# Split operands of a later step laid in attention's room and brought in during its last blocks

**Trace summary.** The page is one execution under the profiler, slowest core; times in us unless marked ns, Lnnn a source line. Parts: engine busy times, 40 slices in busy tenths (PEclk is TensorE's granted clock), DMA queues, the critical chain, the costliest instruction groups (busy, mean ns, idle before and its releaser), DMA issues.

```text
span 1115.2 us, 18294 instructions
## 1 busy us (share of the span) xinstructions
PE 1057.3 (95%) x6504; PEld 988.0 (89%) x6504; DVE 824.0 (74%) x1543; ACT 609.3 (55%) x1120; POOL 513.5 (46%) x595
## 2 busy tenths in 40 slices
PE   4888899999999999998999999989999998999998
PEld 4766799999999999998899999978898988899897
DVE  4999978787878787537795747889584798867561
ACT  4888876868676776434462516445251634534240
POOL 3566755655545563364570504357050536514050
PEclk9999999999999999999999999999999999999999
DMA  4447453436344532363225042422303033331302
GB/s 119 118 134 195 124 129 117 117 98 164 91 116 105 148 94 75 92 171 109 81 67 167 5 122 68 135 81 67 113 1 109 25 123 103 95 125 29 113 1 86
DMA packets 117228, 112.44 MB, mean 101 GB/s; under 512 B 28673, under 2 KB 100497, under 8 KB 117137
## 3 DMA queue, kind: packets, MB, share of 16 engines
q1 hardware_dynamic: 116832, 110.97, 35.1%
q10 hardware_dynamic: 304, 0.30, 0.1%
HBM read 78.12 MB, written 33.10 MB: 100 GB/s over the span
## 4 chain that ended last, share of the span: by engine, by line
PE 70%; DVE 14%; issue 5%; ACT 5%; POOL 2%; DMA 2%; SPq 1%; ACTq 0%; DVEq 0%; POOLq 0%
PE score L836 10%; PE score L797 8%; PE score L718 8%; PE mm L756 6%; PE mm L797 6%; PE tr L733 6%; PE mm L763 6%; PE mm L747 6%; PE tr L836 5%; PE tr L797 3%; PE score L834 3%; DVE prob L939 2%; DVE unit_raw L1008 2%; PE tr L834 1%; PE mm L834 1%
## 5 line engine op out<-in xcount | busy, mean ns | idle before, releaser
L1530 POOL TENSOR_TENSOR gd_lo<-act_ring,gd_hi 128x384 fp32r<-128x384 f32 x144 | 155.8, 1103 | 278.0 <-ACT gd_hi L1319 271.0
L1218 ACT ACTIVATE pt_hi<-tr 128x640 fp32r<-128x640 f32 x144 | 101.7, 706 | 98.7 <-PE tr L733 98.2
L931 DVE TENSOR_REDUCE neg_max<-score 128x1 f32<-128x576 f32 x144 | 108.4, 753 | 27.5 <-PE score L718 23.9
L718 PE MATMUL score<-k_hi,q_sp 128*128 128x288 f32 x320 | 98.3, 323 | 28.9 <-DVE prob L939 20.0
L957 DVE TENSOR_TENSOR pt_lo<-tr,pt_hi 128x640 fp32r<-128x640 f32 x144 | 118.3, 821 | 10.0 <-ACT pt_hi L1218 9.0
L1474 POOL TENSOR_SCALAR thresh<-neg_max,tau_abs 128x1 f32<-128x1 f32 x144 | 42.0, 292 | 178.9 <-DVE neg_max L931 178.3
L939 DVE SCALAR_TENSOR_TENSOR prob<-score,thresh,prob 128x576 f32<-128x576 f32 x144 | 116.3, 808 | 0.0
L733 PE MATMUL tr<-ident,prob 128*128 128x128 f32 x720 | 105.6, 278 | 7.9 <-issue 5.8
L1213 ACT ACTIVATE prob<-score,neg_max 128x576 f32<-128x576 f32 x144 | 106.5, 739 | 7.7 <-DVE neg_max L931 7.4
L733 PEld LDWEIGHTS tr<-ident,prob 128*128 128x128 f32 x720 | 83.5, 143 | 18.5 <-issue 17.5
L718 PEld LDWEIGHTS score<-k_hi,q_sp 128*128 128x128 f32 x320 | 62.3, 195 | 40.6 <-DVE prob L939 30.4
(11 more groups left out here) (171 smaller groups left out, 3231.7 us busy)
## 6 DMA issues: line engine op xcount, KB each, us to landing
pair_raw<-x_t_scratch SPq DMA_DIRECT2D x72, 192.0 KB, 3.2
q_raw<-in_qT SPq DMA_DIRECT2D x64, 144.0 KB, 2.8
k_raw<-in_kT SPq DMA_DIRECT2D x62, 144.0 KB, 2.9
unit_raw<-in_w_in SPq DMA_DIRECT2D x48, 128.0 KB, 2.7
unit_raw<-in_w_out SPq DMA_DIRECT2D x48, 128.0 KB, 2.3
o_parts_scratch<-o_t SPq DMA_DIRECT2D x32, 160.0 KB, 1.8
x_t_scratch<-x_raw SPq DMA_DIRECT2D x8, 576.0 KB, 3.4
part_t_scratch<-y_out SPq DMA_DIRECT2D x8, 576.0 KB, 3.3
```

The costliest lines, as they stand in the source:

```text
L718: m = pe.matmul(score[:, g % 2, half, 0:HALF], q_sp[:, col:col + P], k_part[:, side, half * HALF:half * HALF + HALF], start=e == 0, stop=e ...
L931: dve.tensor_reduce(neg_max[:, r:r + 1], score[:, g % 2, :, 0:HALF], AX.XY, ALU.max, negate=True).then_inc(max_done, 1)
L1218: act.activation(pt_place(pt_hi, x), turned_place(x), ACT.Copy).then_inc(pt_hi_done, 1)
L1530: pool.tensor_tensor(gd_lo[:, u, c, :], act_ring[:, g % 3, :], gd_hi[:, u, c, :], ALU.subtract).then_inc(g_lo_done, 1)
```

**Starting point.**

| | before |
|---|---|
| device time, median of 3 | 1116.97 us (1116.41 to 1117.17) |
| the profiled execution | 1117.04 us, span 1115.2 us |
| PE busy | 1057.3 us (95%) |
| DVE busy | 824.0 us (74%) |
| ACT busy | 609.3 us (55%) |
| POOL busy | 513.5 us (46%) |
| chain that ended last | PE 70%, DVE 14%, issue 5%, ACT 5%, POOL 2%, DMA 2% |

**Computes.**

```python
# q, k, v: (4, 8, 576, 64), tau = 0.02
scores = scale * np.matmul(q, k.transpose(0, 1, 3, 2))
thresh = np.max(scores, axis=-1, keepdims=True) - tau
scores = np.where(scores >= thresh, scores, -1000000000.0)
scores = scores - np.max(scores, axis=-1, keepdims=True)
attn = np.exp(scores)
attn = attn / (np.sum(attn, axis=-1, keepdims=True) + 1e-09)
x = np.matmul(attn, v)                     # laid out as (2304, 512)

h = x @ w1_in                              # (512, 2048)
x = (h * np.clip(h + 3.0, 0.0, 6.0) / 6.0) @ w1_out     # (2048, 512)
h = x @ w2_in
out = (h * (1.0 / (1.0 + np.exp(-1.702 * h)))) @ w2_out
```

**Change tried.**

- The low parts of x's split (xs_lo) move from the room of step 0's x into attention's room. Each unit of w_in gets a tile of its own; five lie in attention's room, and units 5 to 7 where xs_lo lay, in the room of step 0's x.
- Units 0 to 2 of step 1 are loaded from block G - 8 on (G = 144 blocks) instead of G + 4 and brought in at blocks G, G + 2 and G + 4; units 3 and 4 and pairs 0 and 1 in tile MIXED, pairs 2 and 3 and units 5 to 7 in tile MIXED + 1.
- At a step's end the alternating order (bring two, empty some blocks) gives way to one written out (bring_step) on VectorE, ScalarE and GpSimd. The first two w_out units of the next step are loaded at the fourth and second to last block instead of behind the last.
- Before step 2 ScalarE runs a one-element sigmoid at the start of the bringing.

The core of the diff (the removals of the old helpers, GpSimd's matching order and index changes are cut):

```diff
     OUT_ORDER = [n + side * GROUPS for n in range(GROUPS) for side in (0, 1)]
     STEP_UNITS = 2 * GROUPS + FC
-    SEAM_SLOTS = {END - 3: 0, END - 1: 1}
+    SEAM = {G: 0, G + 2: 1, G + 4: 2}
     def unit_of(step, n, i):
...
         y_ring = put("y_ring", at_w + 57344, [P, 3, DM])
-        xs_lo = [put(f"xs_lo{j}", at_x + 10752 * j, [P, len(HIGH_A), TT], F32R) for j in range(2)]
         sum21 = put("sum21", at_w + 63488, [P, TT])
         sum11 = put("sum11", at_x + 21504, [P, TT])
         sum22 = put("sum22", at_x + 23040, [P, TT])
         sum12 = put("sum12", at_x + 24576, [P, 2, TT])
         gd_lo = put("gd_lo", at_x + 27648, [P, 2, FC, TT], F32R)
         at_late = at_x + 52224
-        ws_hi = put("ws_hi", at_late, [P, GROUPS, 2, len(HIGH_B), P], F32R)
-        ws_lo = put("ws_lo", at_late + 28672, [P, GROUPS, 2, len(HIGH_B), P], F32R)
+        unit_at = [at_late + 7168 * i for i in range(5)] + [at_x + 7168 * i for i in range(3)]
+        ws_hi = [put(f"ws_hi{i}", at, [P, len(HIGH_B), P], F32R) for i, at in enumerate(unit_at)]
+        ws_lo = [put(f"ws_lo{i}", at + 3584, [P, len(HIGH_B), P], F32R) for i, at in enumerate(unit_at)]
+        xs_lo = [put(f"xs_lo{j}", at_late + 35840 + 10752 * j, [P, len(HIGH_A), TT], F32R) for j in range(2)]
         xs_hi = [put(f"xs_hi{j}", at_late + 57344 + 10752 * j, [P, len(HIGH_A), TT], F32R) for j in range(2)]
         pair_raw = put("pair_raw", at_late + 78848, [P, 2, 4, TT // 2])
...
         def unit_place(unit):
             step, i = 1 + unit // STEP_UNITS, unit % STEP_UNITS
             if i < 2 * GROUPS:
-                return i % 4 if step == 1 else i % 7
-            return i % 2 if step == 1 else 1 - i % 2
+                return (1, 2, 3, 0, 1, 2, 3, 0)[i] if step == 1 else (0, 1, 2, 3, 0, 4, 5, 6)[i]
+            return 1 - i % 2
         def uses(unit):
...
                     sp.wait_ge(mix_drained, MIX_ITEMS * (done[0] + 1))
                     store_y(done[0])
-                if g == G + 4:
-                    for i in range(4):
+                if g == G - 8:
+                    for i in range(3):
                         load_late_unit(i)
+                if g == G:
+                    load_pair(0)
+                    load_pair(1)
+                if g == G + 5:
+                    load_late_unit(3)
+                    load_late_unit(4)
             load_chunks(MIXED + 1, 0, KC)
-            load_pair(0)
-            load_pair(1)
+            load_late_unit(5)
+            load_late_unit(6)
+            load_late_unit(7)
             store_x(MIXED + 1)
-            load_late_unit(4)
-            load_late_unit(5)
             load_pair(2)
             load_pair(3)
             sp.wait_ge(mm_drained, first_item(MIXED + 1))
             store_y(MIXED)
-            load_late_unit(6)
-            load_late_unit(7)
+            load_late_unit(8)
+            load_late_unit(9)
             sp.wait_ge(mm_drained, first_item(TILES))
             store_y(MIXED + 1)
-            load_late_unit(8)
-            load_late_unit(9)
             for d in range(DENSE):
                 units = next_units(d)
...
                     load_pair(4 * d + 5)
                 if units is not None:
-                    for i in range(7):
+                    for i in (0, 1, 2, 3, 5, 6, 7):
                         load_late_unit(units + i)
                 if d + 1 < DENSE:
                     load_pair(4 * d + 6)
                     load_pair(4 * d + 7)
+                if units is not None:
+                    load_late_unit(units + 4)
                 for b in range(blocks_y(d)):
                     store_block(d, b)
                     if b > 0:
                         load_part(d, b + 2)
-                    if b == 2 and units is not None:
-                        load_late_unit(units + 7)
-                if units is not None:
-                    load_late_unit(units + 8)
-                    load_late_unit(units + 9)
+                    if units is not None and b == blocks_y(d) - 4:
+                        load_late_unit(units + 2 * GROUPS)
+                    if units is not None and b == blocks_y(d) - 2:
+                        load_late_unit(units + 2 * GROUPS + 1)
             last = first_block(DENSE) - 1
             for b in range(last - 2, last + 1):
                 sp.wait_ge(block_stored[b % 3], 16 * on_ring(b))
...
@@ -1086,6 +1056,45 @@
                     dve.wait_ge(block_loaded[g % 3], 16 * parts_on_ring(d, b))
                     r = dve.scalar_tensor_tensor(out=place, in0=bank, scalar=scale, in1=place, op0=ALU.mult, op1=ALU.add)
                 r.then_inc(y_drained, 1)
+            def bring_step(d):
+                x, w = 4 * (d + 1), next_units(d)
+                left = blocks_y(d) - 6
+                low_pair(x)
+                low_pair(x + 1)
+                pair_sums(x)
+                pair_sums(x + 1)
+                unit_sums(w)
+                unit_sums(w + 1)
+                low_pair_sums(x)
+                low_pair_sums(x + 1)
+                unit_sums(w + 2)
+                empty_block(d, 0)
+                unit_sums(w + 3)
+                low_unit_sums(w + 1)
+                empty_block(d, 1)
+                empty_block(d, 2)
+                low_pair(x + 2)
+                low_pair(x + 3)
+                low_unit_sums(w + 3)
+                pair_sums(x + 2)
+                pair_sums(x + 3)
+                if left:
+                    empty_block(d, 3)
+                unit_sums(w + 4)
+                unit_sums(w + 5)
+                low_pair_sums(x + 2)
+                low_pair_sums(x + 3)
+                empty_block(d, 3 + left // 2)
+                unit_sums(w + 6)
+                low_unit_sums(w + 5)
+                unit_sums(w + 7)
+                if left:
+                    empty_block(d, 5)
+                empty_block(d, 4 + left)
+                low_unit_sums(w + 7)
+                empty_block(d, 5 + left)
             row_max(0)
             row_max(1)
...
                 if g in LOW_X:
                     low_x(*LOW_X[g])
-                if g in SEAM_SLOTS:
-                    unit_sums(SEAM_SLOTS[g])
+                if g - 1 in SEAM:
+                    unit_sums(SEAM[g - 1])
+                if g - 3 in SEAM and SEAM[g - 3] % 2:
+                    low_unit_sums(SEAM[g - 3])
             for ti in range(MIXED, TILES):
                 base = first_item(ti)
                 for c in range(FC):
                     gated(ti, h_bank[c % len(h_bank)], c).then_inc(mm_drained, 1)
-                    if ti > MIXED and c == 0:
-                        dve.wait_ge(x1_stored, 16 * TILES)
-                        low_pair(0)
-                        low_pair(1)
-                    if ti > MIXED and c == 2:
-                        pair_sums(0)
-                        pair_sums(1)
-                    if ti > MIXED and c == 4:
-                        low_pair_sums(0)
-                        low_pair_sums(1)
-                order, behind = coming(-1), emptied_behind(-1)
-                empty = 0
-                for two, many in zip(order, behind) if ti > MIXED else ():
-                    bring(two)
-                    while empty < many:
-                        dve.wait_ge(mm_filled, base + FC + empty + 1)
-                        drain_y(ti, y_bank[empty], empty).then_inc(mm_drained, 1)
-                        empty += 1
-                    bring_low(two)
-                for m in range(empty, KC):
+                    if ti == MIXED and c in (4, 7):
+                        unit_sums(3 + c // 7)
+                    if ti == MIXED and c == 6:
+                        low_unit_sums(3)
+                    if ti > MIXED and c in (2, 4):
+                        low_pair(1 + c // 2)
+                    if ti > MIXED and c in (3, 5):
+                        pair_sums(1 + c // 2)
+                    if ti > MIXED and c == 7:
+                        low_pair_sums(2)
+                if ti == MIXED:
+                    for q in range(2):
+                        low_pair(q)
+                        pair_sums(q)
+                    low_pair_sums(0)
+                else:
+                    low_pair_sums(3)
+                    unit_sums(5)
+                    unit_sums(6)
+                for m in range(KC):
                     dve.wait_ge(mm_filled, base + FC + m + 1)
                     drain_y(ti, y_bank[m], m).then_inc(mm_drained, 1)
                     if ti == MIXED and m == 1:
                         for k in range(KC):
                             low_x(ti + 1, k)
-                        for two in coming(-2):
-                            bring(two)
-                            bring_low(two)
+                        low_pair_sums(1)
+                    if ti > MIXED and m == 0:
+                        low_unit_sums(5)
+                        unit_sums(7)
+                    if ti > MIXED and m == 1:
+                        low_unit_sums(7)
```

(159 more changed lines are left out.)

45 lines of the change are left out of this document (21 added, 24 removed).

**Predicted.** TensorE was taken to bound the kernel from attention's end on; its losses where split operands are made would shrink by 2.0 + 4.5 + 1 + 5.5 + 1 = 14 us, to 1103.5 us, range 1098 to 1110.

**After the run.** New time over old: 0.9936, so faster.

The changed kernel took 1109.99 us (median of 5, 1108.83 to 1111.42) against 1116.97 us: ratio 0.9936, 95% interval 0.9923 to 0.995. That is 7.0 us less, where 13.5 us were forecast. The profiled execution took 1109.99 us, its span is 1108.2 us.

The account below looks back on a forecast made before the run.

Parts of the forecast that it names:

- The late transfer of w_in: 460 to 490 us: w_in transfer lands late, TensorE idle 2.09 us; loads issued twelve blocks earlier win 2.0 us.
- The relief of the first round of step 1 and the tile before it: 510 to 571 us: five units, half of x done earlier; wins 4.5 of 6.5 us idle, 1 us clock.
- The two later step ends: 729 to 765 and 923 to 956 us: reordering and early w_out loads win 5.5 of 8.0 us idle, 1 us clock.
- The step that failed: Later step ends: VectorE, busy 26.18 of 29 us, can only lose waits for ScalarE and GpSimd, about 5 us delay.
- The forecast's counter-case: Step ends: bank freed only after block 5 is emptied; 3 us for each of two, 1123 us; slower: 0.06.
- The clock: Granted clock of 0.93 and 0.95 in two stretches costs some 3.5 us; 1 us won there, 1 at later step ends.

**Why the forecast had the direction right and the size twice too high.**

The kernel came out 7.0 us faster, at 1109.99 us, where 1103.5 us was forecast. That this lies inside the range of 1098 to 1110 us is luck: two of the five executions took more than 1110 us, and one of the forecast's main terms did not come at all. The main cause of the measured gain is the seam behind attention: with the seam alone the kernel took 1111.07 us, with the new step ends alone 1117.01 us, against 1117.38 us without either. The main cause of what is missing from the forecast is that VectorE and GpSimd hold each other up at the step ends: with GpSimd's subtractions there given to VectorE, the changed kernel took 1099.58 us.

**The late transfer of w_in, taken at 2.0 us: right, but a new wait came behind it.** TensorE's idle time between 460 and 490 us fell from 2.09 to 0.66 us. From 490 to 510 us it then stood idle for 3.20 us, where it had been busy throughout: the pair work brought forward stood in VectorE's order before the low part of step 0's last tile of x, and TensorE waited 3.9 us for it. The forecast counted what units and pairs leave behind and not what they are put in front of.

**The relief of the first round of step 1 and the tile before it, taken at 4.5 us of idle time and 1 us of clock: right for the round.** Its 3.00 us of idle time from 536 to 571 us went to nothing, and that of 510 to 536 us fell from 3.48 to 1.37 us. With the new wait set against it, the seam brought 6.3 us in place of the 7.5 us that the terms add up to. That these are so close is in part luck too, for the forecast counted idle time. From 460 us to the first y block of step 1 TensorE's idle time fell by 3.4 us (8.58 to 5.23) and its busy time by 3.0 us (102.31 to 99.35) for the same 679 matmuls. In an even run a matmul starts every 0.17 us, but one with nothing close behind it is shown with its full 0.33 us, so many short waits cost more than their idle time. The forecast had no term for that, nor for the new wait.

**The two later step ends, taken at 5.5 us of idle time and 1 us of clock: this term failed.** They brought 0.7 us. From the first y block of a step's last round to that of the next round the trace shows 70.17 us in place of 68.91 at the first end and 65.26 in place of 67.22 at the second. TensorE's idle time over these was 8.0 us before and 8.1 after. The step that failed is "reordering can only take out its waits for ScalarE and GpSimd, about 5 us of delay". It took those waits as time in which VectorE could have worked, and its busy time as work. Much of that busy time was standing still beside GpSimd.

Take VectorE's stretch from the first y block to its first combination. At the second end 3.4 us of waits went (2.7 for GpSimd's subtractions, 0.7 for ScalarE), the same 70 instructions kept VectorE busy 38.87 us in place of 36.67, and the first combination came only 1.3 us sooner (41.35 us for 42.66). At the first end the same 3.4 us of waits went and VectorE was busy 0.7 us longer (37.70 us for 36.98), but the change also brought 4.1 us of new waits, and the first combination came 1.4 us later. Set against the lengths they have without GpSimd's work (282 to 293 ns for the unit sums, 350 to 360 for the pair sums, 754 and 950 ns for the low parts of x), VectorE's operations took 9.0 us too long in that stretch before and 10.3 us after at the first end, 7.5 and 10.3 us at the second: an estimate from the sums of their durations. Over the whole kernel VectorE was busy 833.9 us for 824.0; most of this rise came with the seam, which alone gave 830.1 us.

The 4.1 us of new waits at the first end have two sources. The sigmoid placed in front of the bringing loaded its table, 1.28 us, before the first split, and VectorE's first low part began 4.85 us after the first y block in place of 3.32; with it, 2.1 us more went in waits for ScalarE. And y block 5 was emptied last but two, so that the old part of block 7 was fetched late and VectorE waited 2.0 us for it. Moving the sigmoid three instructions later, alone, (1111.1 us) won nothing that could be measured: 2.1 us of waits went, and VectorE was busy 1.3 us longer. Emptying blocks 3 to 5 together (1109.49 us) won nothing either, but there the wait for an old part only moved to another block and grew to 2.7 us. The two edits together were not tried beside GpSimd's subtractions; with those moved to VectorE they brought nothing (1100.7 us with them, 1099.58 without). The forecast's counter-case, a late block that holds the next round's banks, was seen in the trace, 5.2 us of wait on blocks 4 and 5. It was not the cause: with the blocks out of the way TensorE waited 4.2 us for VectorE's split of x.

**What shows the cause.** With GpSimd's twelve subtractions per step end given to VectorE, the already busier engine, the changed kernel took 1099.58 us, 10.4 us less. TensorE took 63.2 and 61.8 us over the two ends, for 70.2 and 65.3; with those subtractions cut to one column it took 62.4 and 61.8 us. The same move took 10.9 us off the kernel before (1106.57 us for 1117.43 us) and worked as well with the new seam and the old order of bringing (1099.56 us). The order is worth nothing that the times show; who subtracts is worth 10 us. At the seam the same holds: pair sums of VectorE took 0.85 us beside GpSimd's making of x, 0.36 us without. Given that work too, with the low part of x ahead of the pairs, VectorE had it ready almost in time (TensorE waited 0.7 us for it, not 3.9), and the kernel took 1095.78 us where the same kernel without this step took 1100.7 us. How much of that is the move and how much the order was not separated. Another order, with one pair behind the low part of x and the making of x left on GpSimd, took the changed kernel to 1108.7 us (1105.0 to 1111.51), which is not clear of its 1109.99 us.

The Trainium skill, "SBUF — State Buffer", section "Who interferes with whom", says that a VectorE instruction with two SBUF inputs contends with a GpSimd instruction that reads SBUF, by an exclusive lock held for the whole instruction. The trace agrees: subtractions on SBUF tiles went from 0.28 to 1.1 us beside GpSimd's operations of 1.0 to 1.3 us. VectorE's emptying of the blocks, with one input in PSUM, kept its 0.55 us before, after and with the subtractions moved.

**The clock, taken at 2 us won in all.** Little of it came. At the seam the rows lost 1.8 us of clock before (0.93 of 26 us) and 1.5 after (0.95 of 20 us and 0.98 of 26). At the second later end 0.95 over 33 us became 1.00, which is 1.6 us, but other runs of the same code did not keep that (see the last section). At the first later end it went the other way. Before, 4.68 us of idle time were spread over 28 us (729 to 757), and the granted clock stayed at 1.00. After, 4.98 us of idle time fell between 723 and 731 us, and the clock was 0.50 from 727 to 731 us and 0.74 from 731 to 735: the lower level, 1.2 GHz of 2.4. Of the 7.0 us by which moving the subtractions shortened that passage, 4.6 us are idle time; the other 2.3 us go with the clock, which was 0.95 over the passage and 1.00 with the subtractions moved.

**What to carry to other kernels.**

Idle time of VectorE while it waits for GpSimd is not all spare capacity: where both took two inputs from SBUF here they took turns, so overlapping them turned most of a wait into stretched instructions (at the second end 3.4 us of waits became 2.2 us of busy time), and what has to be compared is GpSimd's time for the operation (1.15 us here) with VectorE's (0.55 us). Read the mean time of one instruction beside the idle time: the same form with 282 and 852 ns on one page is a stall that the waits don't list. And when a reorder moves work forward, look for what it is put in front of on the same engine.

**What the runs showed of the hardware.**

- An instruction of VectorE that is held up by GpSimd shows as busy and not as idle. VectorE's stretch from the first y block to the first combination, at the second end, was 42.66 us with 2.7 us of waits for GpSimd and 36.67 us busy, 41.35 us with no such wait and 38.87 us busy, and 37.01 us with GpSimd's twelve subtractions done by VectorE itself.
- The granted clock was not the same for the same code and nearly the same idle time. The second later end with one wait of 2.8 us and 2.8 to 3.0 us of idle time had a clock of 1.00 over the passage in the changed kernel (65.26 us), 0.97 with the sigmoid moved (66.41 us) and 0.95 with only the order in the seam changed (67.61 us), though nothing in the code of that passage differed. Single profiles of these kernels differ there by 2 us, as much as the change won at this end.
- The table load took 1.28 us wherever it stood. The Trainium skill, "ScalarE: Activation LUTs", section "What ACT_TABLE_LOAD costs", gives about 1283 ns, and the trace agrees. What it is worth to move it depends on whether VectorE waits behind it: at most the 0.84 us by which the first combination came sooner here.
